# Linear attention feeding two expert layers: state tiles in two buffers, result splits later in the order, jobs 8 to 11 at later slots, two of five result moves issued by ScalarE

## The diff under test

`state_in` gets a second buffer, by the job's parity, and `carry_state` waits for the result of the job before last. The early jobs' slots become ten, so that jobs 8 to 11 stand at slots 30, 33, 36 and 39 in place of 27, 31, 35 and 39; `LONE_JOBS` is 9. A unit's x is split three slots after its job's last products in place of two, bounded by the block's start, and behind DVE's low parts of the weights in the slot. ScalarE issues two of the five moves of every job. Ahead of the slots ScalarE copies both halves of job 1's result, PE has dummy products between the stages of jobs 0 and 1, and the two first `first_product`s are interleaved by k. Casts of weights 4 and 5 stand between the first two jobs of `start_g`. `chain_decays` stands two slots later.

```diff
--- before.py
+++ after.py
@@ -26,7 +26,8 @@
 SPACING = 4
-EARLY_SLOTS = (3, 8, 12, 16, 20, 24)
+EARLY_SLOTS = (3, 8, 12, 16, 20, 24, 30, 33, 36, 39)
+LONE_JOBS = 9
...
@@ -54,7 +55,7 @@
-    CASTS_BEFORE = 6
+    CASTS_BEFORE = 4 + LAG
     CAST_AT = {0: 6, 1: 7, 4: 8, 5: 9, 6: 10, 7: 11, 8: 12, 9: 13, 10: 14, 11: 15}
...
@@ -99,13 +100,13 @@
     for d, slot in JOB_SLOT.items():
-        near = d >= 1 + len(EARLY_SLOTS) and d + 1 in JOB_SLOT
+        near = d >= LONE_JOBS - 1 and d + 1 in JOB_SLOT
         ATTEND_AT[JOB_SLOT[d + 1] if near else slot + 3] = d
...
-    LONE_JOBS = FIRST_JOBS + len(EARLY_SLOTS)
     STATES_AT = {slot + (2 if d < LONE_JOBS else 0): d for slot, d in SLOT_JOB.items()}
...
@@ -152,7 +153,7 @@
                 if layer == 0:
-                    slot = ATTEND_SLOT[2 * (first + i) + (1 if k else 0)] + 2
+                    slot = min(ATTEND_SLOT[2 * (first + i) + (1 if k else 0)] + 3, STEPS * blk - LAG - 1)
                 else:
...
@@ -193,7 +194,7 @@
         k_turned = sb("k_turned", [P, GROUPS * ROWS])
-        state_in = sb("state_in", [ROWS, 2, 2, UNIT, ROW_B])
+        state_in = sb("state_in", [ROWS, 2, 2, 2, UNIT, ROW_B])
         state = sb("state", [ROWS, PAIRS, DH])
...
@@ -224,7 +225,6 @@
         crossed = sem("crossed")
-        other_half_copied = sem("other_half_copied")
         x_moved = [sem(f"x_moved{i}") for i in range(2)]
...
@@ -413,7 +413,7 @@
                 wait(sp, x_split, SPLITS_BEFORE[blk])
-                for to, src in moves(d)[MOVED_BY_ACT if d < FIRST_JOBS else 0:]:
+                for to, src in moves(d)[MOVED_BY_ACT:]:
                     sp.dma_start(to, src).then_inc(x_moved[d % 2], 16)
...
@@ -441,7 +441,6 @@
             move_y(0)
-            sp.wait_ge(other_half_copied, 1)
             move_y(1)
...
@@ -552,16 +551,22 @@
-            def copy_y(d, both=True):
+            def copy_y(d):
                 act.wait_ge(y_ready, d + 1)
...
                 wait(act, x_moved[d % 2], 16 * MOVES * (d // 2))
-                if both:
-                    nc.scalar.copy(y_half(d, 1), result_of(d, 1))
+                nc.scalar.copy(y_half(d, 1), result_of(d, 1))
                 nc.scalar.copy(y_half(d, 0), result_of(d, 0)).then_inc(y_copied, 1)
+
+            def move_y(d):
+                act.wait_ge(y_copied, d + 1)
+
+                wait(act, x_split, SPLITS_BEFORE[block_of(d // 2)])
+                for to, src in moves(d)[:MOVED_BY_ACT]:
+                    nc.scalar.dma_start(to, src).then_inc(x_moved[d % 2], 16)
...
@@ -623,20 +628,13 @@
             cast_weights(3, 0)
-            copy_y(0)
-            act.wait_ge(y_copied, 1)
-            for to, src in moves(0)[:MOVED_BY_ACT]:
-                nc.scalar.dma_start(to, src).then_inc(x_moved[0], 16)
-            copy_y(1, both=False)
-            act.wait_ge(y_copied, 2)
-            act.wait_ge(other_half_copied, 1)
-            for to, src in moves(1)[:MOVED_BY_ACT]:
-                nc.scalar.dma_start(to, src).then_inc(x_moved[1], 16)
-            for m in range(4, CASTS_BEFORE):
-                cast_weights(m, 0)
+            for d in range(FIRST_JOBS):
+                copy_y(d)
+                move_y(d)
             for j in range(LAG):
...
                 make_high(j)
+                cast_weights(4 + j, 0)
             for slot in range(SLOTS):
...
@@ -648,6 +646,8 @@
                         make_high(j)
+                if slot in ATTEND_AT:
+                    move_y(ATTEND_AT[slot])
                 if t == STEPS - 1 and blk < LAST:
...
@@ -735,7 +735,7 @@
                 def seen(c, half):
-                    return state_in[:, half, :, c, 0:DH]
+                    return state_in[:, d % 2, half, :, c, 0:DH]
...
@@ -743,7 +743,7 @@
-                wait(dve, y_ready, d)
+                wait(dve, y_ready, d - 1)
                 if s == 0:
...
@@ -760,10 +760,6 @@
-
-            def copy_other_half(d):
-                dve.wait_ge(y_ready, d + 1)
-                nc.vector.tensor_copy(y_half(d, 1), result_of(d, 1)).then_inc(other_half_copied, 1)
...
@@ -819,7 +815,6 @@
             scan_decay(2)
-            copy_other_half(1)
             invert(2, 0)
...
@@ -833,19 +828,19 @@
                     scale(READY_SLOT[slot])
+                for m in DVE_LOWS.get(slot, ()):
+                    make_w_low(m)
                 for blk, i, k in SPLIT_AT.get(slot, ()):
                     split_x(blk, i, k)
-                for m in DVE_LOWS.get(slot, ()):
-                    make_w_low(m)
                 if slot + 1 in READY_SLOT and READY_SLOT[slot + 1] == FIRST_JOBS:
...
                     scan_decay(READY_SLOT[slot + 3])
-                    chain_decays(READY_SLOT[slot + 3])
                 if READY_SLOT.get(slot + 2, 0) > FIRST_JOBS:
...
                     invert(READY_SLOT[slot + 1], 1)
+                    chain_decays(READY_SLOT[slot + 1])
                 if slot in SLOT_JOB:
...
@@ -948,7 +943,7 @@
                         at = (u * UNIT + c) * P + half * HALF
-                        found = mm(place_of(u, c, half, head, n), state_in[rows, half, u, c, 0:n], qt[rows, at:at + HALF],
+                        found = mm(place_of(u, c, half, head, n), state_in[rows, d % 2, half, u, c, 0:n], qt[rows, at:at + HALF],
                                    start=(half, u) not in begun, stop=False, skip_group_check=True)
...
@@ -979,7 +974,7 @@
-            def first_product(j):
+            def first_product(j, tiles=range(KT)):
                 blk, m, n, layer = j // STEPS, j % STEPS, width(j), layer_of(j)
...
@@ -990,14 +985,15 @@
                 ps = h_ps[j % 2][:, 0:n]
-                for k in range(KT):
+                for k in tiles:
                     cols = slice(k * P, (k + 1) * P)
...
                     last = mm(ps, w_lo[:, m, cols], x_hi[:, blk % 2, k, 0:n], start=False, stop=(k == KT - 1))
-                last.then_inc(h_ready, 1)
+                if KT - 1 in tiles:
+                    last.then_inc(h_ready, 1)
...
@@ -1016,25 +1012,30 @@
-            def warm_up(products):
+            def warm_up(products, free=h_ps[0]):
...
                 for _ in range(products):
-                    mm(h_ps[0][0:ROWS, 0:2 * P], restart[:, 0:ROWS], restart[:, 0:2 * P], start=True, stop=True)
+                    mm(free[0:ROWS, 0:2 * P], restart[:, 0:ROWS], restart[:, 0:2 * P], start=True, stop=True)
...
             turn_keys(0)
+            warm_up(2)
             update_states(0)
+
+            warm_up(3, o_ps[2])
             score(1)
             turn_keys(1)
+            warm_up(1, a_ps)
             update_states(1)
...
             warm_up(10)
-            for j in range(LAG):
-                first_product(j)
+            for k in range(KT):
+                for j in range(LAG):
+                    first_product(j, (k,))
             for slot in range(SLOTS):
...
```

## The program it belongs to

```python
def _attn_ref(q, k, v, alpha):                 # (4, 8, 768, 48) each
    state = zeros((B, H, D, D))
    for t in range(S):
        state = alpha[:, :, t, :, None] * state + einsum('bhd,bhe->bhde', k[:, :, t], v[:, :, t])
        y[:, :, t] = einsum('bhd,bhde->bhe', q[:, :, t], state)
    return y

def reference(...):
    x = attn_out.transpose(0, 2, 1, 3).reshape(B * S, H * D)   # 3072 tokens x 384
    h = x @ moe_w_in                                           # 384 x 2048
    x = maximum(0.01 * h, h) @ moe_w_out                       # 2048 x 384
    h = x @ moe2_w_in
    g = where(h > 0.0, h, exp(minimum(h, 0.0)) - 1.0)
    return g @ moe2_w_out
```

## Where the time went without the edit

| what | value |
| --- | --- |
| time, median of 3 runs | 897.59 us (897.35 to 899.11) |
| profiled execution: time, span | 899.64 us, 896.3 us |
| PE busy | 876.8 us (98%) |
| DVE busy | 496.4 us (55%) |
| ACT busy | 295.3 us (33%) |
| POOL busy | 65.0 us (7%) |
| mean granted clock of TensorE | 0.99 of full speed |
| PE's share of the chain that ended last | 93% |

### One profiled run, no edit

How to read it: one execution, slowest core, us unless ns; L and a number is a source line. 1 busy time by engine, 2 the same in 40 slices (tenths; PEclk the granted TensorE clock), 3 DMA queues, 4 the chain that set the end, 5 groups by cost and what they waited for, 6 DMA issues and landing times.

```text
span 896.3 us, 16792 instructions
## 1 busy us (share of the span) xinstructions
PE 876.8 (98%) x6830; PEld 734.9 (82%) x6830; DVE 496.4 (55%) x923; ACT 295.3 (33%) x557; POOL 65.0 (7%) x64
## 2 busy tenths in 40 slices
PE   7979999999999999999999999999999999999998
PEld 5978888888888888888888888888888888888886
DVE  6788896566556666552124455455454454454443
ACT  2434233223322323322344432322322322322322
POOL 6240000000000000000045400000000000000000
PEclk7899999999999999999999999999999999999999
DMA  7744432223112331200222300200200200200101
GB/s 228 202 121 137 108 93 70 57 71 103 50 50 56 106 72 50 84 11 18 72 70 73 139 1 1 71 0 1 71 1 1 70 1 1 71 1 0 36 1 35
DMA packets 50715, 53.85 MB, mean 60 GB/s; under 512 B 8784, under 2 KB 44368, under 8 KB 50640
## 3 DMA queue, kind: packets, MB, share of 16 engines
q1 hardware_dynamic: 47680, 39.72, 16.2%
q0 software_dynamic: 2304, 12.58, 4.2%
q10 hardware_dynamic: 656, 0.49, 0.2%
HBM read 38.62 MB, written 9.44 MB: 54 GB/s over the span
## 4 chain that ended last, share of the span: by engine, by line
PE 93%; DVE 4%; DMA 1%; issue 1%; SPq 1%; POOL 0%; ACT 0%; DVEq 0%; POOLq 0%
PE h_ps L997 15%; PE o_ps L1012 14%; PE h_ps L999 14%; PE h_ps L998 14%; PE o_ps L1014 14%; PE o_ps L1013 14%; PE s_ps L951 2%; DVE q_k_decay L692 1%; PE s_ps L977 1%; PE s_ps L883 1%; DMA x_raw<-y_pair 1%; PE a_ps L894 1%; PE h_ps L1022 1%; SPq L417 1%; PE a_ps L923 0%
## 5 line engine op out<-in xcount | busy, mean ns | idle before, releaser
L804 DVE TENSOR_TENSOR g_lo<-g,g_hi 128x512 fp32r<-128x512 f32 (+1 forms) x208 | 134.5, 646 | 228.8 <-ACT g_hi L593 82.1
L997 PE MATMUL h_ps<-x_hi,w_hi 128*128 128x512 f32 (+1 forms) x624 | 236.8, 379 | 5.6 <-POOL w_lo L498 3.2
L1012 PE MATMUL o_ps<-g_hi,w_hi 128*128 128x512 f32 (+1 forms) x624 | 234.8, 376 | 0.0
L999 PE MATMUL h_ps<-x_hi,w_lo 128*128 128x512 f32 (+1 forms) x624 | 233.1, 373 | 0.0
L1014 PE MATMUL o_ps<-g_hi,w_lo 128*128 128x512 f32 (+1 forms) x624 | 233.0, 373 | 0.0
L998 PE MATMUL h_ps<-x_lo,w_hi 128*128 128x512 f32 (+1 forms) x624 | 232.9, 373 | 0.0
L1013 PE MATMUL o_ps<-g_lo,w_hi 128*128 128x512 f32 (+1 forms) x624 | 232.9, 373 | 0.0
L997 PEld LDWEIGHTS h_ps<-x_hi,w_hi 128*128 128x128 f32 x624 | 117.8, 189 | 27.1 <-POOL w_lo L498 3.4
L1012 PEld LDWEIGHTS o_ps<-g_hi,w_hi 128*128 128x128 f32 x624 | 117.9, 189 | 21.4
L999 PEld LDWEIGHTS h_ps<-x_hi,w_lo 128*128 128x128 f32 x624 | 117.8, 189 | 20.8
L1014 PEld LDWEIGHTS o_ps<-g_hi,w_lo 128*128 128x128 f32 x624 | 117.8, 189 | 20.8
(11 more groups left out here) (92 smaller groups left out, 457.7 us busy)
## 6 DMA issues: line engine op xcount, KB each, us to landing
w_raw<-w_layers POOLq DMA_DIRECT2D x16, 768.0 KB, 4.7
q_k_decay<-qkd SPq DMA_DIRECT2D x32, 224.0 KB, 4.1
x_raw<-x_mid SPq DMA_DIRECT2D x6, 768.0 KB, 5.9
x_mid<-y_out SPq DMA_DIRECT2D x5, 768.0 KB, 4.6
q_k_decay<-qkd SPq DMA_DIRECT2D x16, 227.5 KB, 3.2
q_k_decay<-qkd SPq DMA_DIRECT2D x32, 112.0 KB, 2.9
x_raw<-y_pair SPq DMA_DIRECT2D x69, 48.0 KB, 2.0
v_t<-v_pairs SPq DMA_DIRECT2D x16, 192.0 KB, 4.3
```

The source lines that it names most:

```text
L804: nc.vector.tensor_tensor(g_lo[:, j % G_SLOTS, 0:n], g[:, s, 0:n], g_hi[:, j % G_SLOTS, 0:n].bitcast(F32), ALU.subtract).then_inc(g_lo_rea ...
L997: mm(ps, w_hi[:, m, cols], x_hi[:, blk % 2, k, 0:n], start=(k == 0), stop=False)
L999: last = mm(ps, w_lo[:, m, cols], x_hi[:, blk % 2, k, 0:n], start=False, stop=(k == KT - 1))
L1012: mm(ps, w_hi[:, m, cols], g_hi[:, s, 0:n], start=(m == 0), stop=False)
```

## A guess before measuring

PE was taken to bound the kernel from 131 us on, so gains lay before: 6.9 + 1.5 + 1 = 9.4 us, taken as 9 us because some waits return. Predicted 888.6 us, from 883.5 to 893.5.

## On the chip

The edit hardly moved the run time (-0.46%).

| | before | after |
| --- | --- | --- |
| median over the runs of both | 898.40 us (895.25 to 900.94, 19 runs) | 893.64 us (890.49 to 899.25, 19 runs) |
| profiled execution: time, span | 899.64 us, 896.3 us | 891.72 us, 890.0 us |
| mean granted clock | 0.99 | 0.998 |
| PE busy | 876.8 us | 876.1 us |

The ratio is 0.9954, with a 95% interval from 0.9939 to 0.9970: 4.8 us less by the medians, 6.3 us by the two profiled spans. The profiled execution of the changed kernel is one of its faster ones: its span is 890.0 us, the median span of its 19 runs 891.9 us. That of the kernel before is an ordinary one (896.3 us, and 896.1 us is the median span of 20 later runs). The time that was forecast was 888.6 us, from 883.5 to 893.5, so the way was right and the gain was about half of what was expected.

A forecast was written before the change was run, and what follows sets the result against it.

The forecast's parts named there:

- this stall: From 53.7 us, DVE waits before the split of x and PE behind it: 5.2 us of waits plus 1.7 us of clock, 6.9 us.
- the second block of 256: From 106 to 112 us, bound by DVE: two state buffers and later jobs 8 and 9 save about 1.5 us.
- the start: Ahead of the slots, dummy products may raise the clock and products by k start sooner: 1 us, with the changes there.
- less 0.4 us: Taken off the sum of 9.4 us to give 9 us, as some waits will come back under another name.
- the blocks of 512: From 131 us on, PE is busy nearly all the time with the same products: nothing expected beyond some tenths.
- I take off all of that: Low part ahead of the split, split a slot later, two queues for moves: all 6.9 us of waits and clock go.
- the way to a slower kernel: New dummies and ScalarE's issues delay PE in each job of the first 131 us: 901 us; slower by over 0.2%, chance 0.05.

## Review

### Why the prediction was right in its way and too high in its size

The main cause of the measured 4.8 us is the end of one stall near 54 to 68 us. Before, DVE stood for 3.21 us in front of a split whose x had not landed, a weight's low part behind it; PE waited 2.0 and 3.0 us in turn, and the granted clock fell to 0.50 after it. From the scores of job 3 to those of job 4 the kernel before took 19.01 us, the changed one 14.04 us. With the later split alone on the kernel before, the time was 894.01 us beside 898.31 us, the same ratio as the whole change, 0.9954. In the changed kernel with the moves returned to SP, putting the split back too cost 4.8 us (896.17 beside 891.37 us).

The sum of the prediction was 6.9 us for this stall, 1.5 us for the second block of 256 and 1 us for the start, less 0.4 us, and nothing for the blocks of 512. In the two profiled executions the same terms came to 5.0, 0.6, 1.6 and minus 0.9 us, 6.3 us in all.

**The stall, put at 6.9 us: its size was right, but not all of it was gained.** The prediction added two waits of PE, 5.2 us, and 1.7 us of low clock, and took off both. With the late split and the moves left to SP, the stretch took 12.28 us, 6.7 us less than before: 5.0 us of waits and 1.7 us of clock. In the changed kernel it took 14.04 us: the clock came back whole, of the waits 3.3 us. The step that failed is "I take off all of that". Two queues for the moves were counted as a help; what SP does with the time that it saves was left out. With three moves in place of five, SP comes sooner to its loads of a later job's q and k, ahead of GpSimd's load of 768 KB of weights, which is issued at 49.72 us. With the moves returned to SP they come 1 us behind that load, which is then issued at 53.62 us. SP's first such load in the changed kernel, and then with the moves on SP:

```profile
49.45 0.58 SPq L390 DMA_DIRECT2D q_k_decay<-qkd  x1
```

```profile
54.59 1.23 SPq L390 DMA_DIRECT2D q_k_decay<-qkd  x1
```

What the queues moved in the changed kernel, from 51.5 to 53.5 us and from 53.5 to 55.4 us (packets, MB, share of the 16 engines; q0 is GpSimd's queue with the weights, q1 is SP's):

```profile
q0 software_dynamic: 101, 0.62, 85.6%
q1 hardware_dynamic: 120, 0.11, 18.3%
...
q1 hardware_dynamic: 437, 0.42, 80.7%
q0 software_dynamic: 41, 0.16, 22.2%
```

and in the first 2 us of the same load with the moves on SP, from 54.9 to 56.9 us:

```profile
q0 software_dynamic: 87, 0.53, 91.9%
q1 hardware_dynamic: 2, 0.00, 0.5%
```

The load's first packet comes 1.8 us behind its issue, not 1.3 us, and its end leaves beside SP's loads: 0.16 MB in 1.9 us. With the moves on SP the last 0.25 MB left in 0.9 us, beside 0.07 MB of SP's. From its issue to the cast of what it brought it took 6.83 us, not 4.97 us, and PE waited 1.69 us for the low part made from it, not 0.2 us. ScalarE's own moves are not what it shares the engines with: their last packet ended at 50.77 us, 0.7 us ahead of its first. In the five kernels whose moves came from SP alone the load took 4.97 to 5.63 us by this measure, and 6.82 to 7.00 us in the three whose moves came from two queues. That the second queue lengthens it is shown by the run that takes it away; that it does so by SP's earlier loads is read from the packets, and no run held those loads back. The Trainium skill, page "DMA: Bandwidth & Descriptors", section "Queues, rings and completion order", says that each DMA engine takes turns between the queue rows that have work, packet by packet. The trace agrees in kind, by the two queues' packets from 53.5 to 55.4 us; no run here counts the turns.

The 1.8 us that the stretch lost to it did not all reach the time. In the profiled execution with the moves on SP, a later wait of 1.27 us was followed by a low clock (0.82, 0.50 and 0.82 from 78 to 84 us), and the changed kernel kept its full clock behind the same wait, of 1.35 us there. From job 3's scores to the copy of the last block's result the two executions differ by 1.4 us (833.64 us in the changed kernel, 832.23 us with the moves on SP). The medians cannot price it: 891.37 us with the moves returned (7 runs), but also 891.44 us with the split put back alone (4 runs), where the stretch was 14.20 us.

**Parts of the change were added up as help against one wait; either the split's place or the second queue ended DVE's part of it.** With the split put back alone in the changed kernel the time was 891.44 us, with the moves put back alone 891.37 us, neither slower than 893.64 us. With both put back it was 896.17 us, a ratio of 0.9980 with 1.0001 inside its interval, and DVE's wait was 3.38 us again. On the kernel before the two are not equal: the late split alone gave the whole ratio, the moves alone 896.34 us beside 898.31 us. Which half of the late split does it, the later slot or the low part ahead of it, was not run apart.

**The second block of 256, put at 1.5 us: 0.6 us came.** Job 4's to job 7's scores took 38.58 us in place of 39.20 us. The waits that were priced did shrink, by 0.92 us: 0.54 and 1.10 us of waiting for DVE before job 7's scores became one of 0.72 us. But PE's wait for DVE ahead of job 4's last products, which the prediction left out, grew from 1.00 to 1.35 us. Over all kernels that were run the shorter waits hold: job 6's to job 7's scores took 12.34 to 13.08 us in the four kernels with two state buffers and the later jobs, and 13.87 to 14.26 us in the four without. These parts were never run alone, so which of them does it is not shown. From job 7 on to the first block of 512's result nothing was gained (105.69 us after, 105.40 us before; with split and moves both put back 105.32 us).

**The blocks of 512, put at "some tenths": about a third of a microsecond is lost in each of the first three.** ScalarE's two issues stand ahead of its copy of a block's result, and PE's first product into that bank waits. The timeline of ScalarE in the changed kernel, at the end of the second block of 512:

```profile
284.89 0.52 ACTq L569 DMA_DIRECT2D x_raw<-y_pair  x1
285.32 0.59 ACT L598 ACTIVATE g_hi<-h_ps 128x512 fp32r<-128x512 f32 x1
285.44 0.61 ACTq L569 DMA_DIRECT2D x_raw<-y_pair  x1
286.15 1.56 ACT L612 COPY y_out<-o_ps 128x512 f32<-128x512 f32 x3 [0.23 <-issue]
```

and PE at the same place:

```profile
286.44 0.39 PE L994 MATMUL h_ps<-x_hi,w_lo 128*128 128x512 f32 x1
286.88 0.47 PE L1008 MATMUL o_ps<-g_hi,w_hi 128*128 128x512 f32 x1
```

The second starts 0.44 us after the first, where 0.23 us is usual, and the product behind it 0.31 us later. This block takes 76.26 to 76.27 us with these issues and 75.94 to 75.96 us without them, over all kernels that were run. In the first block it is 105.69 us in the changed kernel and 105.32 us with the moves on SP. The prediction named ScalarE's issues as the way to a slower kernel; the mechanism is there, at a small part of the price.

**The start, put at 1 us: 1.6 us in the profiled execution, and about nothing on average.** The granted clock is indeed 1.00 from 10 to 24 us in the changed kernel, against 0.50 from 14 to 26 us before. But the dummies now end at 24.5 us, x is not there, and PE stands for 1.76 us and then runs most of its first real products at half the clock (0.66 from 26 to 28 us, 0.50 to 30 us). With the start alone, on the kernel before, the clock was 0.70 to 0.72 from 20 to 26 us and the dummies lasted to 27.8 us, until x was there. In the five profiled executions with the new start, job 2's scores begin at 36.97, 37.08, 37.49, 40.49 and 40.87 us; in the three with the old one at 38.16, 38.18 and 38.60 us. The means are 38.6 and 38.3 us. The two late ones are told by one thing: the last of the moves of the first x was issued at about 25 us, behind the load of weights (24.73 and 24.40 us), and the second part of x was split at 28.82 and 29.65 us; in the other three it was issued ahead of the load, and the split had begun by 26.7 us. The windows of the latest, the changed kernel with the moves of later jobs put back:

```profile
26.00:28.00 2.00, 0.95 (x6) 0.77 (x6) 0.18 (x1) 0.00 (x0) 0.00 (x0) 1.00 0.86 315
28.00:30.00 2.00, 0.00 (x0) 0.00 (x0) 0.32 (x2) 0.00 (x0) 0.00 (x0) 0.52 1.13 267
30.00:32.00 2.00, 1.45 (x7) 1.48 (x8) 1.25 (x6) 0.00 (x0) 0.00 (x0) 0.50 1.26 237
32.00:34.00 2.00, 1.80 (x8) 1.54 (x8) 0.39 (x1) 1.15 (x3) 0.00 (x0) 0.50 1.15 248
```

PE does nothing from 28 to 30 us, and the clock is at half from then to about 35 us. With the start alone, on the kernel before, the ratio was 0.9985 (0.9966 to 1.0004). That this is also why the medians differ by 4.8 us where the two profiled spans differ by 6.3 us, and why the changed kernel's runs spread over 9 us, is argued from one profile of each kernel and not shown.

### What to carry to other kernels

When one wait on an in-order engine has several remedies in a change, price the wait once and ask what the engine behind it waits for next: here the wait for the next weights stood 5 us behind. A second queue for small transfers also frees the first issuer sooner: ask what it issues next, and beside which load that will run. Dummy products that keep the clock up have to last until the data is there in the worst run; here gaps of 1.8 us and more right before the real work cost the wait and then 3 to 7 us at half the clock. And one trace can mislead: a wait of 1.27 us cost the clock in one execution, while one of 1.35 us at the same place and one of 1.69 us at another did not in the changed kernel's.

### What the runs showed of the hardware that was not expected

A 16 KB move that SP issued about when the 768 KB load began took 3.1 to 3.6 us to land in all five kernels whose five moves came from SP, and 1.8 us where two engines had issued the moves earlier. In the kernel before, the 48 KB move right behind it took 5.22 us, where 2.0 us is usual, and it is this one that DVE waited for. POOL's subtraction of 128x768 elements took 3.48 us in two kernels and 1.80 to 1.86 us in the others at the same place; in the kernel before, DVE's multiplication of 112x96 elements beside it (62.85 us) took 1.85 us where 0.26 us is usual. In the changed kernel the 128x256 subtraction on DVE beside POOL's took 1.61 us, not 0.41 us:

```profile
58.03 1.61 DVE L800 TENSOR_TENSOR g_lo<-g,g_hi 128x256 fp32r<-128x256 f32 x1 [0.48 <-ACT g L586]
```

It ends at 59.64 us, just behind POOL's at 59.36 us. The Trainium skill, page "SBUF — State Buffer", section "SBUF: two separate sides", says that GpSimd and a DVE operation with two operands in SBUF share a pair of ports that one of them holds for its whole instruction; this row agrees with it, while why POOL's own time was once 3.48 and once 1.83 us beside the same reciprocal of DVE stays open.
